# Half blocks at both ends of a fused mixing and two-layer feed-forward kernel

### Which function is being tuned?

```python
def _attn_ref(x, weight_gen):                # x (2, 4096, 192), weight_gen (2, 4096, 8, 7)
    w = weight_gen - np.max(weight_gen, axis=-1, keepdims=True)
    w = np.exp(w)
    w = w / (np.sum(w, axis=-1, keepdims=True) + 1e-09)     # 7 taps a head and token
    x_pad = np.concatenate([np.zeros((B, K - 1, D)), x], axis=1)
    ...
    out = np.einsum('bshk,bskhg->bshg', w, x_unf)           # causal mix of 7 tokens

def _moe_ref(x, w_in, w_out):                # w_in (192, 2048), w_out (2048, 192)
    h = x @ w_in
    return (h * (1.0 / (1.0 + np.exp(-h)))) @ w_out

def _moe2_ref(x, w_in, w_out, a, b):         # same shapes, other weights
    h = x @ w_in
    P = a[0] + a[1] * h + a[2] * h**2 + a[3] * h**3
    Q = 1.0 + np.abs(b[0]) * np.abs(h) + np.abs(b[1]) * h**2
    return (P / (Q + 1e-6)) @ w_out
```

### What does the change do?

The blocks become a first one of 256 tokens, fifteen of 512 and a last one of 256, so 17 bodies run in place of 16. The rows of x of the first two blocks are loaded together at the start, and the reload of the second block's rows is gone. The first layer's weights arrive in four lots of two steps, each with its matching rows of the output weights, and are split lot by lot inside the first body. The taps are normalised in two lots in place of three: 6 tokens a partition at the start, 58 in the second body (before, 4 and 4 at the start, and 56 in the first body). The second layer's weights are split by ScalarE at the last step of the first body (before, at the fifth step). Gates are no longer held back: the last out-projections of the block before the last follow the usual order.

```diff
-    NB = TPP // J
+    NB = TPP // J + 1
     NT = J * P
+    EDGE = J // 2
...
-            body(0)
-            body(1)
-            with eng.Fori(2, NB - 1) as b:
+            for b in range(3):
                 body(b)
-            body(NB - 1)
+            with eng.Fori(3, NB - 2) as b:
+                body(b)
+            for b in range(NB - 2, NB):
+                body(b)
...
+        def edge_block(b):
+
+            return only1(b) or only2(b)
+
+        def count(b):
+
+            return EDGE if edge_block(b) else J
+
+        def token(b):
+
+            return 0 if only1(b) else b * J - EDGE
+
+        def width(b):
+
+            return count(b) * P
...
-        TAP_LOTS = [(0, J), (J, 2 * J), (2 * J, TPP)]
+        TAP_LOTS = [(0, EDGE + J), (EDGE + J, TPP)]
         HK = H * K
 
-        WIN_CUTS = [[(0, 1), (1, 4), (4, STEPS)], [(0, STEPS)]]
+        WIN_CUTS = [[(0, 2), (2, 4), (4, 6), (6, STEPS)], [(0, STEPS)]]
...
             load_taps(0)
-            sp.dma_start(xc[:, HALO * D:], x_rows[:, 0:J * D]).then_inc(s_x, 16)
-            load_taps(1)
-
-
-            sp.wait_ge(s_zero, 1)
-            for e in range(BATCH):
-                lo, hi = e * BPART + 1, (e + 1) * BPART
-                sp.dma_start(xc[lo:hi, 0:HALO * D], x_rows[lo - 1:hi - 1, (TPP - HALO) * D:]).then_inc(s_x, 16)
-            sp.dma_start(raw[0][:, 0:F], w_in1[0:P, :]).then_inc(s_win[0], 16)
-            for q in range(2):
-                sp.dma_start(raw[0][q * DB:(q + 1) * DB, F:2 * F], w_in1[P:D, :]).then_inc(s_win[0], 16)
-            sp.dma_start(wout[0][:, :, :], w_out1.rearrange("(f p) d -> p f d", p=P)).then_inc(s_wout[0], 16)
-            load_taps(2)
+            sp.dma_start(xc[:, HALO * D:(HALO + EDGE) * D], x_rows[:, 0:EDGE * D]).then_inc(s_x_first[0], 16)
+            for lo, hi in HALO_PARTS:
+                sp.dma_start(xc[lo:hi, 0:HALO * D], x_rows[lo - 1:hi - 1, (TPP - HALO) * D:]).then_inc(s_x_first[0], 16)
+            load_win(0, w_in1, 0)
+            load_wout(0, w_out1, 0)
+            load_win(0, w_in1, 1)
+            sp.dma_start(xc[:, (HALO + EDGE) * D:], x_rows[:, EDGE * D:(EDGE + J) * D]).then_inc(s_x_first[1], 16)
+            load_wout(0, w_out1, 1)
+            for cut in (2, 3):
+                load_win(0, w_in1, cut)
+                load_wout(0, w_out1, cut)
+            load_win(1, w_in2, 0)
             sp.dma_start(aneg[:, :], coef_a.partition_broadcast(P)).then_inc(s_coef, 16)
             sp.dma_start(babs[:, :], coef_b.partition_broadcast(P)).then_inc(s_coef, 16)
-            back = HALO - J
-            sp.wait_ge(s_attn, 2)
-            sp.dma_start(xc[:, back * D:], x_rows[:, 0:(ROWS - back) * D]).then_inc(s_x, 16)
-            for e in range(BATCH):
-                lo, hi = e * BPART + 1, (e + 1) * BPART
-                sp.dma_start(xc[lo:hi, 0:back * D], x_rows[lo - 1:hi - 1, (TPP - back) * D:]).then_inc(s_x, 16)
-            sp.dma_start(raw[1][:, 0:F], w_in2[0:P, :]).then_inc(s_win[1], 16)
-            for q in range(2):
-                sp.dma_start(raw[1][q * DB:(q + 1) * DB, F:2 * F], w_in2[P:D, :]).then_inc(s_win[1], 16)
-            sp.dma_start(wout[1][:, :, :], w_out2.rearrange("(f p) d -> p f d", p=P)).then_inc(s_wout[1], 16)
+            load_taps(1)
+            load_wout(1, w_out2, 0)
...
-                        last = nc.tensor.matmul(h[:, q, :], w[:, f * P:(f + 1) * P], v[:, :],
+                        last = nc.tensor.matmul(h[:, q, :], w[:, f * P:(f + 1) * P], v[:, 0:width(b)],
...
-                    first_out2 = i == LAG and only1(b - 1)
-                    if i >= LAG and have(b - 1) and not late(b - 1) and not first_out2:
+                    if i >= LAG and have(b - 1):
...
             def alone(b):
 
                 out1(b, STEPS - 1)
+                out2(b - 1, STEPS - LAG)
                 transpose_x2(b)
-                in2(b, 0)
-                out2(b - 1, 0)
-                out2(b - 1, 1)
-                in2(b, 1)
-                out2(b - 1, 2)
-                in2(b, 2)
-                for i in range(3, STEPS):
+                for i in range(STEPS):
                     in2(b, i)
-                    if i < STEPS - 1:
-                        out2(b - 1, i)
-                    out2(b, i - LAG_ALONE)
-                out2(b, STEPS - 3)
-                out2(b - 1, STEPS - 1)
-                out2(b, STEPS - 2)
-                out2(b, STEPS - 1)
+                    if 0 < i + 1 < LAG:
+                        out2(b - 1, STEPS - LAG + i + 1)
+                    if i >= LAG_ALONE:
+                        out2(b, i - LAG_ALONE)
+                for i in range(STEPS - LAG_ALONE, STEPS):
+                    out2(b, i)
...
-                    if first and i == STEPS - 1:
+                    if only1(b) and i in (0, 2, 4):
+                        split_win_hi(0, 1 + i // 2)
+                    if only1(b) and i == STEPS - 1:
+                        split_win_hi(1, 0)
                         act.wait_ge(s_coefs, 2)
-                    if first and i == 2:
-                        taps_exp(2)
-                    if first and i == 4:
-                        split_win_hi(1)
+                    if only1(b - 1) and i == 2:
+                        taps_exp(1)
...
+                mix_lots = {i: [i - 1] for i in range(1, len(MIX_LOTS))}
+                if only1(b - 1):
+                    mix_lots = {3: [0, 1], 4: [2, 3], 5: [4], 6: [5]}
...
+                    if only1(b) and i in (0, 2, 4):
+                        split_win_lo(0, 1 + i // 2)
+                    if only1(b - 1) and i == 2:
+                        taps_dve(1, True)
+                    if have(b + 1):
+                        for lot in mix_lots.get(i, []):
+                            mix(b + 1, lot)
+                    if i % 2 == 1:
                         for step in pair(b - 1, i - 1):
                             refine_start(*step)
                         for step in pair(b - 1, i - 1):
...
                     else:
                         for step in pair(b - 1, i - 2) if i > 0 else pair(b - 2, STEPS - 2):
                             divide(*step)
-                    if first and i == 1:
-                        taps_dve(2, False)
-                    if first and i == 3:
-                        taps_dve(2, True)
-                    if first and i == STEPS - 1:
+                    if only1(b - 1) and i == 1:
+                        taps_dve(1, False)
+                    if only1(b) and i == STEPS - 1:
...
             taps_dve(0, False)
             taps_dve(0, True)
             for lot in range(len(MIX_LOTS) - 1):
                 mix(0, lot)
             split_win_lo(0, 0)
-            taps_dve(1, False)
             split_lo(x1_psum(0), xa_hi[0], xa_lo[0], xb_hl[0], 0, s_x1_hi, s_x1_lo)
-            split_win_lo(0, 1)
-            split_win_lo(0, 2)
-            taps_dve(1, True)
             iterations(dve, body)
```

More of the change, by code:

```diff
@@ L47, in causal_mix_then_two_ffn_kernel @@
     LAG_ALONE = 3
+    FIRST_ROWS = HALO + EDGE + J
     BPART = SEQ // TPP
@@ L76, in causal_mix_then_two_ffn_kernel @@
         tap_stat = sb("tap_stat", [P, TPP, H])
-        mixing_sizes = [TPP * H * K, ROWS * D, J * D, J * D, 2 * J * D]
-        late_g = sb("late_g", [P, max(STEPS * 2 * NT, sum(mixing_sizes))])
+        mixing_sizes = [TPP * H * K, FIRST_ROWS * D, J * D, J * D, 2 * J * D]
+        mixing = sb("mixing", [P, sum(mixing_sizes)])
         edge = [sum(mixing_sizes[:n]) for n in range(len(mixing_sizes) + 1)]
[L82 to L88, removed]
+        taps = mixing[:, edge[0]:edge[1]].rearrange("p (t h k) -> p t h k", h=H, k=K)
+        xc = mixing[:, edge[1]:edge[2]]
+        mixed = mixing[:, edge[2]:edge[3]].rearrange("p (j d) -> p j d", d=D)
+        attn = mixing[:, edge[3]:edge[4]].rearrange("p (c n) -> p c n", n=2 * D)
+        prod = mixing[:, edge[4]:edge[5]].rearrange("p (a j d) -> p a j d", a=2, d=D)
         y1s = sb("y1s", [P, J // 2, 2 * D])
@@ L110, in causal_mix_then_two_ffn_kernel @@
         s_zero = sem("s_zero")
+        s_x_first = [sem(f"s_x_first{n}") for n in (0, 1)]
         s_x = sem("s_x")
@@ L113, in causal_mix_then_two_ffn_kernel @@
         s_coefs = sem("s_coefs")
-        s_taps = [sem(f"s_taps{n}") for n in (0, 1, 2)]
-        s_win = [sem(f"s_win{n}") for n in (1, 2)]
-        s_wout = [sem(f"s_wout{n}") for n in (1, 2)]
+        s_taps = [sem(f"s_taps{n}") for n in (0, 1)]
+        s_win = [[sem(f"s_win1_{n}") for n in range(4)], [sem("s_win2")]]
+        s_wout = [[sem(f"s_wout1_{n}") for n in range(4)], [sem("s_wout2")]]
         s_win_hi = sem("s_win_hi")
         s_win_lo = sem("s_win_lo")
-        s_tap_dve = [sem(f"s_tap_dve{n}") for n in (0, 1, 2)]
+        s_tap_dve = [sem(f"s_tap_dve{n}") for n in (0, 1)]
         s_tap_exp = sem("s_tap_exp")
@@ L181, in only2, with taken, slot @@
             return isinstance(b, int) and b == NB - 1
[L183 to L191, removed]
+        def edge_block(b):
```

(145 more changed lines are left out.)

160 lines of the change are left out of this document (75 added, 85 removed).

### What does the profiler show before the change?

How to read it: one execution, slowest core, us unless ns; L and a number is a source line. 1 busy time by engine, 2 the same in 40 slices (tenths; PEclk the granted TensorE clock), 3 DMA queues, 4 the chain that set the end, 5 groups by cost and what they waited for, 6 DMA issues and landing times.

```text
span 1327.3 us, 18041 instructions
## 1 busy us (share of the span) xinstructions
PE 1284.5 (97%) x6848; PEld 1170.4 (88%) x6848; DVE 1193.9 (90%) x1149; ACT 1009.5 (76%) x1012; POOL 1.7 (0%) x8
## 2 busy tenths in 40 slices
PE   2999999999999999999999999999999999999888
PEld 2888999999999999999999999999999999999777
DVE  6979898989989899898999989899898999987997
ACT  3467877877877877877877877877877877878975
POOL 0000000000000000000000000000000000000000
PEclk9999999999999999999999999999999999999989
DMA  9400000000000000000000000000000000000000
GB/s 255 106 6 4 28 12 30 12 30 0 12 30 12 30 0 12 30 12 30 12 30 0 12 30 12 30 0 13 28 12 30 12 30 0 12 0 13 1 0 24
DMA packets 10373, 31.46 MB, mean 24 GB/s; under 512 B 1013, under 2 KB 5491, under 8 KB 9713
## 3 DMA queue, kind: packets, MB, share of 16 engines
q1 hardware_dynamic: 10352, 31.19, 7.6%
HBM read 24.89 MB, written 6.29 MB: 23 GB/s over the span
## 4 chain that ended last, share of the span: by engine, by line
PE 92%; ACT 3%; DVE 2%; issue 1%; DMA 1%; SPq 0%; DVEq 0%; ACTq 0%
PE y L350 48%; PE h L339 42%; DMA num<-in_moe_w_in_dram 1%; DVE den L654 1%; PE y L317 1%; PE h L317 0%; ACT inv L515 0%; ACT L482 0%; DVE num L637 0%; ACT num L500 0%; PE y L339 0%; ACT g L482 0%; DVE den L661 0%; DVE num L645 0%; PE y L319 0%
## 5 line engine op out<-in xcount | busy, mean ns | idle before, releaser
L350 PE MATMUL y<-wout,g 128*128 128x192 f32 x2048 | 353.6, 326 | 1.5 <-ACT g L482 1.5
L350 PEld LDWEIGHTS y<-wout,g 128*128 128x128 f32 x2048 | 338.0, 190 | 10.7 <-ACT g L482 1.9
L350 PE MATMUL y<-wout,num 128*128 128x192 f32 x1920 | 331.7, 326 | 1.7 <-DVE num L673 1.5
L350 PEld LDWEIGHTS y<-wout,num 128*128 128x128 f32 x1920 | 315.2, 190 | 2.4 <-DVE num L673 1.8
L482 ACT ACTIVATE g<-h 128x1024 f32<-128x1024 f32 x128 | 131.4, 1027 | 168.1 <-PE h L339 161.7
L637 DVE TENSOR_TENSOR num<-num,sq 128x1024 f32<-128x1024 f32 x128 | 156.4, 1222 | 68.2 <-ACT num L500 68.2
L339 PE MATMUL h<-x_a_hi,win_a_hi 128*128 128x512 f32 x504 | 176.8, 432 | 11.1 <-DVE num L645 6.0
L490 ACT ACTIVATE sq<-h 128x1024 f32<-128x1024 f32 x124 | 126.7, 1022 | 66.5 <-PE h L339 66.0
L661 DVE SCALAR_TENSOR_TENSOR den<-den,inv 128x1024 f32<-128x1024 f32 x127 | 150.0, 1218 | 27.7 <-ACT inv L520 27.7
L654 DVE SCALAR_TENSOR_TENSOR den<-sq,babs,den 128x1024 f32<-128x1024 f32 x128 | 163.6, 1278 | 1.7 <-ACT den L507 1.2
L645 DVE SCALAR_TENSOR_TENSOR num<-h,aneg,num 128x1024 f32<-128x1024 f32 x124 | 158.9, 1282 | 3.0
(11 more groups left out here) (82 smaller groups left out, 1043.3 us busy)
## 6 DMA issues: line engine op xcount, KB each, us to landing
late_g<-in_x_dram SPq DMA_DIRECT2D x14, 960.0 KB
out_dram<-y2s SPq DMA_DIRECT2D x15, 384.0 KB, 2.3
wout<-in_moe_w_out_dram SPq DMA_DIRECT2D x2, 1536.0 KB, 22.7
late_g<-in_weight_gen_dram SPq DMA_DIRECT2D x1, 1568.0 KB, 23.5
num<-in_moe_w_in_dram SPq DMA_DIRECT2D x1, 1024.0 KB, 10.6
num<-in_moe_w_in_dram SPq DMA_DIRECT2D x2, 512.0 KB, 14.7
den<-in_moe_w_in_dram SPq DMA_DIRECT2D x1, 1024.0 KB, 11.9
den<-in_moe_w_in_dram SPq DMA_DIRECT2D x2, 512.0 KB, 17.4
```

The costliest lines, as they stand in the source:

```text
L350: last = nc.tensor.matmul(y[:, j // 2, (j % 2) * D:(j % 2 + 1) * D], g[:, q * NT + j * P:q * NT + (j + 1) * P], wout[n][:, f, :], start=(f ...
```

### What were the times without the change?

| what | value |
|---|---|
| median of 3 runs | 1329.83 us (1324.86 to 1330.82) |
| the profiled execution: span | 1327.3 us |
| TensorE matmul busy | 1284.5 us (97%) |
| VectorE busy | 1193.9 us (90%) |
| ScalarE busy | 1009.5 us (76%) |
| longest single wait of TensorE | 22.4 us, for the first mixed block |
| HBM read, written | 24.89 MB, 6.29 MB |

### Did it help?

The kernel now needs 1.7% more time.

The changed kernel took 1350.83 us (median of four runs, 1349.81 to 1351.15), beside 1330.32 us for the kernel before: 20.5 us slower, ratio 1.0166 with a 95% interval of 1.0132 to 1.0200. On another chip the same comparison gave 1349.96 us and 1326.53 us, ratio 1.0151 (1.0109 to 1.0193). The profiled execution has a span of 1348.0 us against 1327.3 us.

What follows compares the result with a forecast made beforehand. The prediction took TensorE to bound the kernel after start-up, so only the two ends move the time: -8.5 (start) + 8 (tap passes, seam) + 2 (halved columns) - 3 (end), about -1.5 us, giving 1328 us, range 1317 to 1340 us.

Steps and rivals of the forecast that it cites:

- TensorE bounds the middle, and its sum doesn't change: From the start-up on: TensorE binds, one layer step costing 2.29 us in-projection and 2.60 us out-projection, unchanged for 8192 tokens.
- The start gains 8.5 us, TensorE beginning near 15 us: Start: mixing steps of about 0.5 us, not 0.9, and x perhaps 1 us sooner; with shorter splits, saves about 8.5 us.
- The tap passes and the seam cost 8 us more than what is lost there now: Second body and before it: TensorE loses about 12 us and 3 us, against about 7 us now, 8 us more.
- the seam: Just before the second body's tap softmax: second weights, now split late, cost TensorE 3 us.
- the sum: Forecast total over start, tap stretch, halved columns and end: -8.5 + 8 + 2 - 3, about -1.5 us.
- the row it names: The 128x224 profile row, used to price each of the tap softmax's four large passes at about 3.4 us.
- Halving the columns costs 2 us: Two half blocks: 320 in-projection matmuls of 256 columns take about 0.12 us against 0.114, 2 us more.
- The end gains 3 us: End: a lone block of 256 halves VectorE's 1.2 us steps, but held-back gates that filled the wait go; 3 us off.
- The strongest way to the other side: Tap passes and late second weights stall TensorE 25 us in all, giving 1339 us; slower by over 0.5% had chance 0.20.

### Why was the prediction wrong?

The forecast was 1328 us, slightly faster than before; the kernel took 1350.83 us, 20.5 us slower. Two causes carry it, in different stretches: the start lost 6.7 us and the end 14.2 us. The softmax of the taps of 58 tokens a partition stands on the path in the second body: with those passes left out the kernel took 1335.84 us, 14 to 15 us less. And in the last body, which runs the first layer of the last half block beside the second layer of the full block before it, TensorE waits for the engines that read the one pair of PSUM banks of the second layer's hidden values, because a half block beside a full one leaves it too little other work: with the gate operations of the full block narrowed, and all matmuls kept, that stretch fell from 87.6 to 74.3 us and the kernel from 1349.96 to 1330.56 us. The two gains add up to more than 20.5 us, because the earlier start, worth about 8 us, had hidden a part of the loss, and because the narrowed gates also shorten the part behind the last body by 6 us.

- **TensorE bounds the middle, and its sum doesn't change.** Right for the middle: thirteen bodies took 1034.7 us before and 1034.5 us after.
- **The start gains 8.5 us, TensorE beginning near 15 us.** Right in size. It began at 14.99 us in place of 22.44, and with the tap passes left out the same work was reached at 164.5 us in place of 172.6, 8.1 us sooner. The closeness is in part luck: thirteen steps of 0.5 us after an x that lands 1 us sooner give 15.7 us, and x landed sooner than that (mixing started at 7.98 us in place of 10.23).
- **The tap passes and the seam cost 8 us more than what is lost there now.** The mechanism was right, the size wrong: with the start's gain, the stretch up to the fourth body came out 6.7 us slower where the sum had it 0.5 us faster. The tap passes were put at 12 us and cost 14.8: TensorE waited 12.0 us for the numerators behind them and then ran slowly. Everything else in the stretch was put at 3 us, for the seam; with the passes left out TensorE was still idle for 5.4 us between its start and the fourth body. What the kernel before lost there was put at 7 us and was near it, 5.8 us of idle time and 1.9 us at a lower clock. So the difference is 12.5 us and not 8; that this explains the miss is worked out from these traces, and only the passes were tested. The passes took 20.65 us in a row, in which the prediction had priced four passes of 3.4 us and the exponential; the reciprocal over 464 elements, 3.06 us, was missing. The 3.4 us was near (3.46 to 3.55 us measured), but it doesn't follow from the row it names: 0.39 us for 224 elements, scaled to 3248, gives 5.7 us. After the wait of 8.5 us the granted clock was 0.50, the lower level. By the Trainium skill, "TensorE: Matmul & The Clock Gate" (Part 1, What's actually happening), a gate passes only half of the clock pulses when the engine has not been busy; the trace agrees, pairs of in-projection matmuls of 256 columns starting 0.43 us apart there and 0.24 us at full clock, not quite twice.
- **Halving the columns costs 2 us.** Right. An in-projection of 256 columns took 1.20 us against half of 2.28; 32 of them make 1.9 us.
- **The end gains 3 us.** This is the step that failed outright: the end lost 14.2 us. The prediction weighed the lone block and the held-back gates, and never asked what the body before it would do, in which the first layer's work is halved and the second layer's is not. There the round of in-projection, ScalarE, two table loads, VectorE and back takes 17.8 to 18.5 us for two steps; TensorE's work fell from 19.5 to 14.8 us and no longer covers it. Leaving out 10.2 us of TensorE's work there gained nothing (1353.02 us): its clock fell, and the rest of the round stayed at 15.9 us; narrowing one of ScalarE's estimates by 0.9 us an instruction gained 4.9 to 5.8 us (1345.04 us), and both estimates 6.3 to 7.1 us (1343.69 us). Holding the gates back again, which the prediction had weighed, and with it a second pair of banks, gave 3.6 to 4.5 us (1346.38 us). The Trainium skill, "ScalarE: Activation LUTs" (What ACT_TABLE_LOAD costs), puts a table load at about 1283 ns; the trace has 1.28 us, twice in every round.
- **The strongest way to the other side** was named as stalls of 25 us at the tap passes and the second weights, 1339 us. The tap passes did stall TensorE, for 14.8 us, and the measured time lies beyond 1339 us, because the larger loss lay at the other end.

What stays open: no run took the half block from one end alone, so the price of the lone block behind the last body (48 us against 8 x (1.20 + 1.30) + 3 x 2.60 = 27.8 us of TensorE's work) is read from the trace, not tested. The kernel before lost much the same there, about 78 us against 8 x 2.28 + 16 x 2.60 = 59.8 us. The narrowed gates also shorten VectorE's work, 69.9 us of 86, and that run alone does not tell the wait for the banks from VectorE's load. Narrowing ScalarE's estimates alone, with VectorE's work kept, accounts for 6.3 to 7.1 us; how the rest divides between the round and VectorE's load is not shown.

### What carries over to other kernels?

Where a body interleaves two layers, one layer's latency round is hidden by the other layer's work. Before shrinking one of them in some body, compare the round (the chain from a write of a buffer to the next write of it) with the work that is left on the bound engine, in every body in which the small block takes part, the last as well as the first. One-off work such as a softmax of inputs is free only where its in-order engine has slack; moved into a body in which that engine feeds a single-buffered operand, most of it is paid: here 14.8 of 20.65 us.

### What did the runs show that was not expected?

- Taking work from TensorE did not make the kernel faster: with 10.2 us less to do in the last body, the granted clock there was 0.84 and 0.81 in the two windows where it had been 1.00, two in-projections of the chain took 4.65 us in place of 2.59, and three of four runs were slower than every run with the work left in (median 1353.02 us against 1350.0 to 1350.8 us).
- VectorE's reciprocal of 464 elements a partition took 3.06 us, where an addition on the same 464 took 0.41 us and a reduction over 3248 elements 3.46 to 3.55 us.
